# A three-part kernel (linear attention, then two feed-forward blocks): another order in its front and end, and two products of a chunk's preparation exchanged between VectorE and GpSimd

**Profile.** One profiled execution on the slowest core, in us unless ns is written; L12 is line 12 of the kernel. 1 busy time (PEld: TensorE's weight loads), 2 busy tenths in 40 slices (PEclk: granted clock), 3 DMA queues, 4 the chain that ended last, 5 costly groups with the idle time before them and its releaser, 6 DMA issues.

```text
span 580.0 us, 10964 instructions
## 1 busy us (share of the span) xinstructions
PE 568.7 (98%) x3796; PEld 557.9 (96%) x3796; DVE 438.9 (76%) x673; ACT 336.1 (58%) x674; POOL 38.0 (7%) x46
## 2 busy tenths in 40 slices
PE   7999999999999999999999999999999999999996
PEld 7998999999999999999999999999999999999996
DVE  7989989867698867698867656867667767767665
ACT  3666766645556544556544546566466556656554
POOL 5101001001011001001001000000000000000000
PEclk9999999999999999999999999999999999999999
DMA  8951262412222322222210051501101202001002
GB/s 188 292 147 31 51 176 74 114 52 63 80 74 70 97 66 61 81 65 79 81 41 0 0 190 66 195 15 37 46 22 62 81 1 84 1 1 54 28 2 85
DMA packets 29090, 42.89 MB, mean 74 GB/s; under 512 B 3568, under 2 KB 21360, under 8 KB 29040
## 3 DMA queue, kind: packets, MB, share of 16 engines
q1 hardware_dynamic: 25584, 37.58, 22.4%
q10 hardware_dynamic: 3456, 4.72, 2.3%
HBM read 32.85 MB, written 9.44 MB: 73 GB/s over the span
## 4 chain that ended last, share of the span: by engine, by line
PE 55%; DVE 23%; ACT 14%; issue 7%; POOL 0%; DVEq 0%; ACTq 0%
PE ps_mm L105 13%; PE ps_mm L107 12%; PE ps_mm L106 12%; DVE cv L884 6%; DVE gate L893 5%; DVE cv L887 5%; ACT cv L627 5%; ACT gate L634 4%; PE ps_scores L1002 4%; PE ps_y L1030 3%; PE ps_y L1031 3%; PE ps_y L1029 3%; ACT h L618 3%; PE ps_update L1019 2%; PE ps_knat L1008 2%
## 5 line engine op out<-in xcount | busy, mean ns | idle before, releaser
L105 PE MATMUL ps_mm<-xm_k,wk 128*128 128x384 f32 x192 | 66.6, 347 | 0.0
L105 PE MATMUL ps_mm<-sqs,wv 128*128 128x384 f32 x192 | 64.9, 338 | 0.5 <-issue 0.5
L107 PE MATMUL ps_mm<-sqs,wv 128*128 128x384 f32 x192 | 64.5, 336 | 0.0
L106 PE MATMUL ps_mm<-sqs,wv 128*128 128x384 f32 x192 | 64.5, 336 | 0.0
L107 PE MATMUL ps_mm<-xm_k,wk 128*128 128x384 f32 x192 | 64.5, 336 | 0.0
L106 PE MATMUL ps_mm<-xm_k,wk 128*128 128x384 f32 x192 | 64.5, 336 | 0.0
L634 ACT ACTIVATE gate<-cv 128x768 f32<-128x768 f32 (+1 forms) x33 | 27.3, 828 | 59.4 <-DVE cv L887 55.8
L837 DVE TENSOR_TENSOR sq<-relu 128x384 f32<-128x384 f32 x64 | 35.3, 552 | 31.1 <-ACT relu L687 29.5
L899 DVE TENSOR_TENSOR gs<-gate,gs 128x768 fp32r<-128x768 f32 (+1 forms) x33 | 30.8, 934 | 28.9 <-ACT gs L640 28.9
L687 ACT ACTIVATE relu<-ps_mm 128x384 f32<-128x384 f32 x64 | 31.4, 491 | 36.3 <-PE ps_mm L107 34.5
L842 DVE TENSOR_TENSOR sqs<-sq,sqs 128x384 fp32r<-128x384 f32 x64 | 45.3, 708 | 6.6 <-ACT sqs L568 5.9
(11 more groups left out here) (146 smaller groups left out, 1572.8 us busy)
## 6 DMA issues: line engine op xcount, KB each, us to landing
raw<-in_qka SPq DMA_DIRECT2D x48, 192.0 KB, 3.6
vz<-in_v SPq DMA_DIRECT2D x24, 288.0 KB, 3.2
raw<-in_qka SPq DMA_DIRECT2D x48, 96.0 KB, 2.8
x_scratch<-rs ACTq DMA_DIRECT2D x24, 192.0 KB, 2.0
x<-x_scratch SPq DMA_DIRECT2D x12, 384.0 KB, 4.4
out_y<-ys SPq DMA_DIRECT2D x24, 192.0 KB, 2.1
sq_landing<-in_w_k SPq DMA_DIRECT2D x3, 512.0 KB, 8.4
stage<-in_w_in SPq DMA_DIRECT2D x3, 512.0 KB, 5.8
```

The costliest lines, as they stand in the source:

```text
L105: nc.tensor.matmul(out_ap, w_hi, x_hi, start=first, stop=False)
L106: nc.tensor.matmul(out_ap, w_hi, x_lo, start=False, stop=False)
L107: return nc.tensor.matmul(out_ap, w_lo, x_hi, start=False, stop=last)
```

**Starting point.**

| what | before |
| --- | --- |
| time, median of 3 runs | 584.45 us (584.44 to 584.9) |
| profiled execution: its own time, its span | 584.47 us, 580.0 us |
| busy: PE, DVE, ACT, POOL | 568.7, 438.9, 336.1, 38.0 us |
| chain that ended last, by engine | PE 55%, DVE 23%, ACT 14%, issue 7% |
| in that chain, the second block's elementwise work | DVE cv 6% and 5%, DVE gate 5%, ACT cv 5%, ACT gate 4% |
| first R tile's first matmul | at 33.47 us |
| first scores | at 12.54 us |
| keys' product on VectorE, chunks 0, 1, 2 | 0.66, 1.39, 0.68 us |

**Task.**

```python
def _attn_ref(q, k, v, alpha):            # (4, 8, 768, 48) each, float32
    for t in range(S):
        state = alpha[:, :, t, :, None] * state + np.einsum('bhd,bhe->bhde', k[:, :, t], v[:, :, t])
        y[:, :, t] = np.einsum('bhd,bhde->bhe', q[:, :, t], state)

def _moe_ref(x, mu_k, mu_r, w_k, w_v, w_r):   # d_model 384, d_ff 1024
    xk = mu_k * x + (1.0 - mu_k) * x_prev     # x_prev: x one step earlier
    xr = mu_r * x + (1.0 - mu_r) * x_prev
    k = np.maximum(xk @ w_k, 0.0)
    v = k * k @ w_v
    r = 1.0 / (1.0 + np.exp(-(xr @ w_r)))
    return r * v

def _moe2_ref(x, w_in, conv_w, w_out):
    h = np.maximum(x @ w_in, 0.0)
    conv_out = ...                            # 3 taps along the sequence, per channel
    gate = 1.0 / (1.0 + np.exp(-conv_out))
    return h * gate @ w_out

# reference: x = attention, heads side by side; x = _moe_ref(x, ...); return _moe2_ref(x, ...)
```

**Modification.** The queries' product (qd) goes from GpSimd to VectorE, behind the second scan; the keys' product (kd) goes from VectorE to GpSimd, behind the first scan, so beside the second. VectorE no longer waits for GpSimd's zeroing of probs before its first scan, but ahead of the first use of probs. In FIRST the step G 2 moves behind A1 3, and one low part of wk from G 2 to X 2. The warming behind A2 2 goes from 24 calls on the identity to 4 calls and nine single-pass matmuls on a weight. The parts of wv are taken in another order. At the end hidden(30) and hidden(31) each come half an add_to_outs (three of six banks) earlier.

```diff
-         ("A2", 1), ("G", 1), ("D", 3), ("A2", 2), ("G", 2), ("X", 0), ("X", 1), ("X", 2), ("R", 0), ("A1", 3), ("X", 3),
+         ("A2", 1), ("G", 1), ("D", 3), ("A2", 2), ("X", 0), ("X", 1), ("X", 2), ("R", 0), ("A1", 3), ("G", 2), ("X", 3),
...
-LOW_STEPS_DVE = {("G", 1): (0, 1, 2), ("G", 2): (3,), ("X", 2): (4, 5), ("Q", 7): tuple(range(6, 14))}
+LOW_STEPS_DVE = {("G", 1): (0, 1, 2), ("X", 2): (3, 4, 5), ("Q", 7): tuple(range(6, 14))}
...
-WARMING = {("D", 0): 25, ("A1", 0): 4, ("A2", 2): 24}
+WARMING = {("D", 0): 25, ("A1", 0): 4, ("A2", 2): 4}
...
-                    + [(wv, g, DM, strips[g]) for g in (6, 7, *range(6))])
+                    + [(wv, g, DM, strips[g]) for g in range(GF)])
...
-                def queries(b, c):
-                    qds = qd[c % 3]
-                    hold(pool, decay_done, b, NC, c + 1)
-                    nc.gpsimd.tensor_tensor(qds[:, :, 1:GAP], head_rows(raw[c % 3], 0), qds[:, :, 1:GAP],
-                                            ALU.mult).then_inc(qd_done, 1)
+                def keys(b, c):
+                    i = c % 2
+                    hold(pool, knat_ps, b, NC - 1, c - 1 if c >= 2 else 0)
+                    hold(pool, scores_done, b, NC, c - 1)
+                    hold(pool, qk_in[c % 3], b, 64, 32 * (c // 3 + 1))
+                    hold(pool, after_done, b, NC, c + 1)
+                    nc.gpsimd.tensor_tensor(kd[i][:, :, :], after[i][:, :, 1:GAP], head_rows(raw[c % 3], 1),
+                                            ALU.mult).then_inc(kd_done, 1)
...
-                    dve.wait_ge(probs_zeros, 1)
                     nc.vector.memset(over_sum[:, :], 0.0).then_inc(over_added, 1)
...
-                def keys(b, c):
+                def decays(b, c):
...
                     hold(dve, state_done, b, NC - 1, max(c - 2, 0))
-                    hold(dve, knat_ps, b, NC - 1, c - 1 if c >= 2 else 0)
-                    hold(dve, kd_done, b, NC, c)
+                    hold(dve, kd_done, b, NC, c - 1)
                     hold(dve, seeds_done, b, NC, c + 1)
...
                     nc.vector.reciprocal(seeds[:, :, 0:1], total[:, :, 0:1]).then_inc(seeds_done, 1)
-                    hold(dve, scores_done, b, NC, c - 1)
-                    hold(dve, qk_in[c % 3], b, 64, 32 * (c // 3 + 1))
-                    nc.vector.tensor_tensor(kd[i][:, :, :], total[:, :, 1:GAP], head_rows(raw[c % 3], 1),
-                                            ALU.mult).then_inc(kd_done, 1)
...
                     nc.vector.tensor_tensor_scan(row(qd[c % 3]), before, row(seeds), 1.0,
                                                  ALU.mult, ALU.add).then_inc(decay_done, 1)
+                    hold(dve, qk_in[c % 3], b, 64, 32 * (c // 3 + 1))
+                    hold(dve, decay_done, b, NC, c + 1)
+                    nc.vector.tensor_tensor(qd[c % 3][:, :, 1:GAP], head_rows(raw[c % 3], 0), qd[c % 3][:, :, 1:GAP],
+                                            ALU.mult).then_inc(qd_done, 1)
...
+                    if isinstance(b, int) and c == 0:
+                        dve.wait_ge(probs_zeros, 1)
...
+                def warm_wide():
+
+                    pe.wait_ge(w_hi_done, GD)
+                    moving = wr[0][:, :, :].rearrange("k g m -> k (g m)")
+                    for width, count in ((512, 5), (256, 4)):
+                        for _ in range(count):
+                            nc.tensor.matmul(ps_mm[NBANK - 1][:, 0:width], wr[0][:, 0, 0:P], moving[:, 0:width], start=True,
+                                             stop=True)
...
                 for i in range(HEAD, NH - 1):
                     hidden(i)
-                    if i < NH - 2:
+                    if i < NH - 3:
                         add_to_outs(i - LAG)
-                add_to_outs(NH - 2 - LAG, range(GD))
+                    elif i == NH - 3:
+                        add_to_outs(i - LAG, range(GD))
+                    else:
+                        add_to_outs(i - 1 - LAG, range(GD, 6))
                 hidden(NH - 1)
...
-                add_to_outs(NH - 2 - LAG, range(GD, 6))
-                for i in range(NH - 1 - LAG, NH):
+                for i in range(NH - 2 - LAG, NH):
                     add_to_outs(i)
```

More of the change, by code:

```diff
@@ L504, in run @@
                         if attends and kind == "D":
-                            queries(b, n)
+                            keys(b, n)
                         if isinstance(b, int):
@@ L939, in run @@
                             if kind == "D":
-                                keys(b, n)
+                                decays(b, n)
                             if kind == "A1":
@@ L1124, in run @@
                             warm(WARMING.get((kind, n), 0))
+                            if (kind, n) == ("A2", 2):
+                                warm_wide()
                         if first and kind in "RKV" and (kind, n) in WEIGHTS_FOR:
```

**Predicted.** TensorE was taken to bound the kernel nearly everywhere, so only front and drain could move the end. First R tile 2.0 us earlier, less 0.3 us before the first K tile, gave 1.7 us: 582.7 us, between 581.3 and 584.3 us.

**After the run.** Run time stayed within half a per cent, up by 0.41%.

The changed kernel takes 586.16 us (median of 11 runs, 585.67 to 589.17) against 584.27 us for the kernel before beside it (11 runs, 583.82 to 584.9). The ratio is 1.0041, with an interval of 1.0031 to 1.005: slower, by about 2 us (the ratio is not that of the two medians). The profiled execution took 585.95 us, with a span of 582.3 us (before: 580.0 us).

The account below looks back on a forecast made before the run.

Parts of the forecast that it names:

- the exchanged products: Middle: swapped products are off TensorE's path; front: VectorE's product close behind GpSimd's in every chunk may cost half a microsecond.
- sum of 1.7 us gained: Front: first R tile near 31.5 instead of 33.5 us, less 0.3 us allowed before the first K tile.
- TensorE's busy share from 80 to 565 us: Middle of the kernel: TensorE busy 484.08 of 485 us, its work there left alone by the change.
- The contention: Each chunk: a keys' product on VectorE took 1.39 us beside a GpSimd product; half a microsecond of front gain may go.
- The front's other terms: Before the first R tile: scores 0.5 us earlier; 1.5 us left of 2.28 us VectorE work moved; shorter warming.
- The first scores: Front: VectorE's 2.06 us wait for GpSimd's zeros goes, but warming matmuls until 12.05 us stay, so 0.5 us counted.
- The first R tile: End of the front: should start near 31.5 instead of 33.5 us.
- The steps moved behind the first R tile: Before the first K tile: state scaling (1.05 us) and one wk low part (1.23 us) come back; 0.3 us allowed.
- The end: Drain: VectorE and ScalarE alternate in the chain, so hidden tiles handed over earlier should gain nothing.
- The way to the other side: After narrower warming TensorE idles, clock falls, R tiles run at half speed: 2.5 us lost, 585.3 us; slower 0.07.

**Why the prediction was wrong.**

It forecast 582.7 us, faster; the time was 586.16 us, slower than the 584.27 us beside it.

The main cause is the collision of GpSimd's keys' product with VectorE's second scan. In 22 of 24 chunks the scan took 2.10 to 2.19 us instead of 1.23 us. With the exchange of the two products alone taken back, the profiled span fell from 582.3 to 578.1 us; with it alone put into the kernel before, the time rose from 584.05 to 589.5 us; with the exchange kept but GpSimd's product started only behind VectorE's, the scan went back to 1.23 us in 23 of 24 chunks and the time to 584.91 us. The exchange as the cause is shown in both directions. The collision's own share is shown for 1.6 us of span, in that last kernel, which pays 2.3 us of new waits for late keys.

Point by point:

- The step that failed: the exchanged products were said to lie off TensorE's path in the middle, and in the front to cost half a microsecond, which its sum of 1.7 us gained left out; the second scan's stretching, 0.88 us in a chunk, stood in no term. In the front the first R tile, at 30.89 us with the exchange undone, came at 33.19 us, 2.30 us later; with GpSimd's product held back it came at 31.41 us, so 1.78 us of that went with the collision. In the middle the preparation of a chunk grew from 3.18 to 4.30 us where VectorE must read TensorE's output bank behind it, at 80 us, and the wait that TensorE had there grew from 0.3 to 2.0 us. Against the kernel with the exchange undone, the changed one lost 2.31 us up to the first K tile's copy, 0.64 us more up to the seventh and 1.15 us more up to the ninth (88 us): 4.10 us in all. Behind that the steady work took it up: the lag to the kernel before was 2.37 us at the ninth copy and at the 64th. So TensorE's busy share from 80 to 565 us was a right reason for nearly all of that stretch, and said nothing of the front and of the first turn of the loop.
- The contention was seen, but in the wrong place. The prediction read one keys' product at 1.39 instead of about 0.68 us beside GpSimd and expected more of that: one product behind another. That came in the first two chunks alone (1.42 instead of 0.69 us). It took the scan as free of it. The trace of before already had three first scans beside GpSimd's queries' product that were stretched in the same way, as this timeline shows (VectorE, then GpSimd):

```profile
82.96 1.99 DVE L774 TENSOR_TENSOR_SCAN after<-raw,starts 112x516 f32<-112x516 f32 x1
```

```profile
82.67 1.19 POOL L499 TENSOR_TENSOR qd<-raw,qd 112x512 f32<-112x512 f32 x1 [24.95 <-DVE qd L785]
```

- And the collisions were not new, only moved. In the kernel before, GpSimd's queries' product fell beside VectorE's low part of a square (sqs) ten times, 1.54 instead of 0.55 us each, about 9.9 us. Nine of the ten lie between 92 and 319 us, where TensorE shows no wait of 0.2 us or more. After the change no sqs is stretched (0.57 us at most), and 22 scans are, 22 x (2.11 - 1.23) = 19 us, at the head of each chunk's chain. The groups of sqs before and after (count | busy us, mean ns of one | idle before):

```profile
L842 DVE TENSOR_TENSOR sqs<-sq,sqs 128x384 fp32r<-128x384 f32 x64 | 45.3, 708 | 6.6 <-ACT sqs L568 5.9
```

```profile
L845 DVE TENSOR_TENSOR sqs<-sq,sqs 128x384 fp32r<-128x384 f32 x64 | 35.5, 554 | 5.1 <-ACT sqs L571 4.5
```

- The front's other terms were near. The first scores came 0.53 us earlier (0.5 us was counted). The first R tile was expected at 31.5 us, 2.0 us earlier; with the exchange undone it was 2.58 us earlier, at 30.89 us.
- The steps moved behind the first R tile (state scaling and one low part of wk) were allowed 0.3 us of TensorE's time in front of the first K tile. With the exchange undone nothing was lost up to that tile's copy, and 0.85 us between the first and the seventh copy; whether these steps took it is not shown. The lead left, 1.73 us, is the forecast sum of 1.7 us, but by luck in part: 0.6 us more gained and 0.55 us more lost nearly cancel.
- The end gained nothing, as forecast. TensorE's waits of 1.1 us for gs in the drain became one of 0.92 us for h; the lag was 2.37 us at the last K tile and 2.3 us at the end.
- The way to the other side that the prediction named, a fallen clock behind the shorter warming, is not what the profiled execution shows: the granted clock is 1.00 from 30 to 40 us, across the wait of 1.66 us. It did happen behind a longer wait, with the exchange alone put into the kernel before: 2.84 us idle, then a clock of 0.50, about 1.7 us lost. Whether it came in the three runs of the changed kernel that took 588 to 589 us stays open.

**What to carry to other kernels.**

An operation moved to GpSimd "beside" a VectorE operation need not be free: here it made a scan of 1.23 us take 2.11 us. Look in the trace of before for the same VectorE operation next to GpSimd work and take its maximum, not its median, as its price. Ask also where the collisions of the kernel before fell; moving them from an operation with slack to the head of a chain can cost more than the move saves. A wait that keeps two engines apart can be worth more than the overlap it gives up: here it gained 1.3 us, although TensorE then waited 2.3 us for the product that came later.

**What the runs showed of the hardware.**

- A VectorE scan and a GpSimd product did not overlap for free, they nearly took turns, and the one that started first kept its time. GpSimd first (16.05 us, 1.18 us long): the scan of 1.23 us that started 0.08 us behind it took 2.19 us, so both were done after 2.27 us, against 1.18 + 1.23 = 2.41 us one behind the other. Scan first, in the first chunk of the changed kernel: the scan kept 1.23 us, GpSimd's product took 1.85 instead of 1.19 us, and VectorE's product behind it 1.42 instead of 0.69 us:

```profile
6.61 1.23 DVE L782 TENSOR_TENSOR_SCAN qd<-raw,seeds 112x516 f32<-112x516 f32 x1
6.96 1.85 POOL L502 TENSOR_TENSOR kd<-after,raw 112x512 f32<-112x512 f32 x1
...
7.94 1.42 DVE L786 TENSOR_TENSOR qd<-raw,qd 112x512 f32<-112x512 f32 x1
```

  The Trainium skill says this in "SBUF — State Buffer", section "Who interferes with whom": a VectorE instruction with two inputs in SBUF contends with a GpSimd instruction that reads SBUF, and the order in which they are issued decides which of them blocks. The trace agrees, with the scan's 2.19 us in one order and the product's 1.85 us in the other.

- Not everything on VectorE is stretched: the masked copy from PSUM (copy_predicated) beside GpSimd's product kept its time, in the kernel before 1.35 us at 14.01 us beside a product of 1.19 us at 14.16 us, and 1.34 us at 21.23 us with none beside it.

- And not every GpSimd instruction stretches a scan: after the change the very first scan (5.12 us) ran beside GpSimd's zeroing of probs (5.15 us), and took 1.23 us; the zeroing took 1.85 us, as in the kernel before, where VectorE waited for it.
